# A fused attention and two-MLP kernel: a v group's load issued two slots sooner, the root moved behind the additions to x, two transposes put in one slot

### What does this kernel compute?

```python
# q, k, v: (4, 8, 576, 64); x: (4, 576, 512)
def attention(q, k, v):
    # coarse: means of 4 neighbouring rows of q, k, v, softmax attention over 144 keys, repeated 4 times
    # local: softmax attention of each query over keys nearer than 4 positions
    return repeat(sm_attn(q_d, k_d, v_d), 4) + local

def moe(x, g_ln, w_ch1, w_ch2):              # w_ch1 (512, 2048), w_ch2 (2048, 512)
    xn = (x - mean(x)) / sqrt(var(x) + 1e-6) * g_ln
    return x + relu(xn @ w_ch1) @ w_ch2

def moe2(x, mu_k, mu_r, w_k, w_v, w_r):      # w_k (512, 1024), w_v (1024, 512), w_r (512, 512)
    x_prev = x shifted by one position
    xk, xr = mu_k * x + (1 - mu_k) * x_prev, mu_r * x + (1 - mu_r) * x_prev
    return sigmoid(xr @ w_r) * (relu(xk @ w_k) ** 2 @ w_v)

out = moe2(moe(attention(q, k, v)))          # float32
```

### Which lines change?

The third v group of batches 1 to 3 is loaded at slot 21 instead of 23 (23 instead of 25 for batch 1). On GpSimd, the root of a unit's variance (`rstd_of`) takes lag 1 instead of 0, and so comes behind the additions to x (`add_y`) that stand at slot 1; its store and the load of its broadcast move from slots 1 and 9 to 3 and 10 behind the variance. The transposes of the second window's probabilities move from slot 17 to 19, where those of the third stand; the third now writes the second bank of the pair psA, and doesn't wait for the second's copy.

```diff
--- before.py
+++ after.py
@@ -72,13 +72,13 @@
     SLOTS = 2 * NF1
     LEAD = 24
     LATER = [(2, "Sd", 0), (5, "S", 0), (5, "Sd", 1), (8, "PdT", 0), (10, "PdT", 1), (11, "S", 1),
-             (13, "PT", 0), (15, "OD", 0), (15, "AV", 0), (17, "PT", 1), (19, "PT", 2), (21, "AV", 1), (24, "M", 0)]
+             (13, "PT", 0), (15, "OD", 0), (15, "AV", 0), (19, "PT", 1), (19, "PT", 2), (21, "AV", 1), (24, "M", 0)]
 
     TOGETHER = {("S", 1): (1, 2), ("AV", 1): (1, 2), ("OD", 0): (0, 1)}
 
 
     OTHERS = 4 * GU
-    SECOND = [("Sd", 1), ("AV", 0)]
+    SECOND = [("Sd", 1), ("AV", 0), ("PT", 2)]
 
     def parts_of(kind, u, n):
         return TOGETHER.get((kind, n), (n,)) if u else (n,)
@@ -87,7 +87,7 @@
 
     OWN_FIRST = [(2, "V", 0)]
 
-    ROOT_OUT, ROOT_IN = 1, 9
+    ROOT_OUT, ROOT_IN = 3, 10
     BEHIND = 2
 
     TURN = {"Tk": [(0, 1), (2, 3), (4, 5)], "Tq": [(0,), (1, 2)]}
@@ -154,7 +154,7 @@
                  ("S", 0): [("sub", 0, 0), ("norm", 0, 3)],
                  ("S", 1): [("sub", 1, 0), ("sub", 2, 0), ("norm", 1, 3), ("norm", 2, 4)],
                  ("AV", 0): [("x_sum", 0, 0)], ("AV", 1): [("x_sum", 1, 0), ("x_sum", 2, 0)],
-                 ("M", 0): [("sq_sum", 0, 2)], ("V", 0): [("rstd", 0, 0)]}
+                 ("M", 0): [("sq_sum", 0, 2)], ("V", 0): [("rstd", 0, 1)]}
 
     def work_at(table, slot):
 
@@ -165,7 +165,7 @@
     V_SUM, V_LOAD = {}, {}
     for b in range(1, B):
         behind = BEHIND if b == 1 else 0
-        for g, (s, load) in enumerate(((16 + behind, 8), (22 + behind, 17 + behind), (28 + behind, 23 + behind), (39, 31))):
+        for g, (s, load) in enumerate(((16 + behind, 8), (22 + behind, 17 + behind), (28 + behind, 21 + behind), (39, 31))):
             V_SUM[SLOTS * (2 * b - 2) + s] = (b, g)
             V_LOAD[SLOTS * (2 * b - 2) + load] = (b, g)
 
@@ -487,6 +487,10 @@
                 at = OTHERS
             return pairs[pair_at(i)][:, :, at:at + KT * cols].rearrange("p a (j c) -> p a j c", c=cols)
 
+        def turned_bank(i):
+
+            return pairs[pair_at(i)][0:RB + KB, int(shares(i)), 0:KT * ROWS]
+
         def vw_slot(w):
             return vw_first[:, w] if w < NW_U else v_win[:, (w - NW_U) % 2]
 
@@ -921,7 +925,7 @@
                 wait_bank_out(pe, i)
                 p = prob_slot("S", u, n)[0:ROWS]
                 for j in range(KT):
-                    ins = nc.tensor.transpose(pairs[pair_at(i)][0:RB + KB, 0, j * ROWS:(j + 1) * ROWS],
+                    ins = nc.tensor.transpose(turned_bank(i)[:, j * ROWS:(j + 1) * ROWS],
                                               p[:, 2 * j * RB:2 * j * RB + RB + KB], ident[0:ROWS, 0:ROWS])
                 ins.then_inc(pt_done, 1)
 
@@ -1189,7 +1193,7 @@
                     act.wait_ge(x2_made, KT * (u - 1))
                 elif u == 0 and n == 2:
                     act.wait_ge(od_done, 1)
-                copy(turned_place("PT", u, n)[0:RB + KB, 0:KT * ROWS], pairs[pair_at(i)][0:RB + KB, 0, 0:KT * ROWS]).then_inc(pt_out, 1)
+                copy(turned_place("PT", u, n)[0:RB + KB, 0:KT * ROWS], turned_bank(i)).then_inc(pt_out, 1)
 
             def od_o(u, n):
                 i = place_of["OD", u, n]
```

### What does the profiler show before the change?

How to read it: one execution, slowest core, us unless ns; L and a number is a source line. 1 busy time by engine, 2 the same in 40 slices (tenths; PEclk the granted TensorE clock), 3 DMA queues, 4 the chain that set the end, 5 groups by cost and what they waited for, 6 DMA issues and landing times.

```text
span 770.2 us, 15782 instructions
## 1 busy us (share of the span) xinstructions
PE 749.9 (97%) x6412; PEld 691.3 (90%) x6412; DVE 434.1 (56%) x815; ACT 275.2 (36%) x656; POOL 225.6 (29%) x260
## 2 busy tenths in 40 slices
PE   5799999999999999999999999999999999999998
PEld 4599999999989999999999999998888888888886
DVE  5875664444644253655354432566686675766655
ACT  5665523223223233223233231456434434333322
POOL 5166763132443223336223222004111111111101
PEclk9999999999999999999999999999999999999999
DMA  9893450220441022252011003712003011010010
GB/s 182 217 303 62 81 119 15 47 68 5 84 92 40 19 51 56 45 101 56 14 25 40 14 1 105 259 60 84 2 1 109 1 38 46 1 55 1 0 55 28
DMA packets 118103, 49.67 MB, mean 64 GB/s; under 512 B 96656, under 2 KB 107152, under 8 KB 118032
## 3 DMA queue, kind: packets, MB, share of 16 engines
q1 hardware_dynamic: 118032, 48.68, 25.0%
HBM read 39.20 MB, written 9.45 MB: 63 GB/s over the span
## 4 chain that ended last, share of the span: by engine, by line
PE 87%; SPq 5%; DVE 2%; POOL 2%; issue 1%; DMA 1%; ACT 1%; DVEq 0%; POOLq 0%; ACTq 0%
PE psH L1010 24%; PE psY L1027 22%; PE psH L1061 13%; PE psY L1082 13%; PE psA L1043 6%; SPq L565 4%; PE psA L913 2%; PE psA L944 1%; SPq L584 1%; PE psA L861 1%; PE psA L924 1%; DMA v_raw<-in_v_dram 1%; PE psA L889 1%; PE psA L874 1%; POOL x L790 1%
## 5 line engine op out<-in xcount | busy, mean ns | idle before, releaser
L1010 PE MATMUL psH<-xc_hi,w_hi 128*128 128x288 f32 x512 | 156.3, 305 | 2.4 <-DVE xc_lo L1523 2.4
L1027 PE MATMUL psY<-h_hi,w_hi 128*128 128x288 f32 x512 | 153.7, 300 | 1.9 <-DVE y_tmp L1555 1.4
L1654 DVE SCALAR_TENSOR_TENSOR h_lo<-psH,h_hi 128x288 fp32r<-128x288 f32 x128 | 58.3, 456 | 166.3 <-ACT h_hi L1347 165.8
L1010 PE MATMUL psH<-xc_lo,w_hi 128*128 128x288 f32 x512 | 151.7, 296 | 0.0
L1010 PE MATMUL psH<-xc_hi,w_lo 128*128 128x288 f32 x512 | 151.6, 296 | 0.0
L1027 PE MATMUL psY<-h_lo,w_hi 128*128 128x288 f32 x512 | 150.8, 294 | 0.0
L1027 PE MATMUL psY<-h_hi,w_lo 128*128 128x288 f32 x512 | 150.7, 294 | 0.0
L1347 ACT ACTIVATE h_hi<-psH 128x288 fp32r<-128x288 f32 x128 | 52.4, 409 | 235.0 <-PE psH L1010 235.0
L835 POOL TENSOR_TENSOR relu_k<-relu_k 128x512 f32<-128x512 f32 (+1 forms) x39 | 38.6, 991 | 244.6 <-ACT relu_k L1309 244.6
L1010 PEld LDWEIGHTS psH<-xc_hi,w_hi 128*128 128x128 f32 x512 | 96.8, 189 | 5.8 <-issue 4.6
L1027 PEld LDWEIGHTS psY<-h_hi,w_hi 128*128 128x128 f32 x512 | 96.1, 188 | 5.1 <-DVE y_tmp L1555 3.7
(11 more groups left out here) (179 smaller groups left out, 1344.0 us busy)
## 6 DMA issues: line engine op xcount, KB each, us to landing
w_raw<-in_moe_w_ch_dram SPq DMA_DIRECT2D x8, 1024.0 KB, 7.1
v_win<-in_v_dram SPq DMA_DIRECT2D x84, 56.0 KB
x_scratch<-x SPq DMA_DIRECT2D x8, 576.0 KB, 4.1
out_dram<-gate SPq DMA_DIRECT2D x17, 256.0 KB, 2.2
raw<-in_q_dram SPq DMA_DIRECT2D x112, 36.0 KB, 2.1
raw<-in_k_dram SPq DMA_DIRECT2D x96, 36.0 KB, 2.0
v_raw<-in_v_dram SPq DMA_DIRECT2D x12, 288.0 KB
x_sh<-x_scratch SPq DMA_DIRECT2D x3, 1026.0 KB, 5.7
```

The lines of the kernel that those rows point to most:

```text
L1010: ins = mm(psH[:, m % 2, 0:N], ws[a][:, kt, f * P:(f + 1) * P], xx[bb][:, kt], start=(kt == 0 and i == 0), stop=(kt == KT - 1 and i == 2))
L1027: ins = mm(psY[:, d, 0:N], ws[a][:, f, d * P:(d + 1) * P], hs[bb][:, m % 2], start=(f == 0 and i == 0), stop=(f == NF1 - 1 and i == 2))
L1654: nc.vector.scalar_tensor_tensor(out=h_lo[:, m % 2], in0=psH[:, m % 2, 0:N], scalar=0.0, in1=h_hi[:, m % 2].bitcast(F32), op0=ALU.max, op1 ...
```

### What were the times without the change?

| | |
|---|---|
| median of 3 runs | 771.04 us (770.75 to 774.77) |
| profiled execution, its own time | 772.22 us |
| its span | 770.2 us |
| TensorE busy | 749.9 us (97%) |
| VectorE busy | 434.1 us (56%) |
| ScalarE busy | 275.2 us (36%) |
| GpSimd busy | 225.6 us (29%) |
| granted TensorE clock | 9 or more tenths in every slice |

### What was predicted before the run?

TensorE was taken as all but dense, waiting at unit starts for y_tmp behind GpSimd's additions and late v. 771.0 - 3.7 (waits) - 0.2 (transposes) = 767.1, put at 767.4 us for waits returning; range 766.2 to 769.8.

### What happened to the run time?

New time over old: 0.996, so close to no change.

| | before | after |
|---|---|---|
| median | 772.69 us (11 runs, 770.75 to 774.77) | 769.21 us (11 runs, 768.73 to 770.17) |
| ratio | | 0.996, 95% interval 0.995 to 0.997 |
| span of the profiled execution | 770.2 us | 767.2 us |
| TensorE busy | 749.9 us | 747.5 us |

More runs of the kernel before on the same chip moved its median from 771.04 to 772.69 us. The change makes the kernel faster by 3.5 us, 0.45%, clear of the scatter.

What follows compares the result with a forecast made beforehand.

Steps and rivals of the forecast that it cites:

- The chain of waits: Starts of units 1, 3 and 5: late third v load, v sum, root, two additions, y_tmp, then TensorE.
- The load overtakes the queue, not just two slots: SyncE's queue: issue moves from 221.02 to 212.44, 8.6 us sooner, past windows and flips; longest wait 7.8 us.
- The wait for v goes in all three units: GpSimd in units 1, 3 and 5: its 16.7 us of waiting for v, in three places, goes.
- The root behind the additions: GpSimd: takes 0.82 us more off the chain in units 1, 3 and 5, and off the last unit's.
- the weight loads' 3.7 us of waiting: TensorE's weight loads wait 3.7 us for y_tmp in eight places; the forecast counted 3.7 us less.
- The longer root path has slots in hand, and later stages pass the gain on: Root path has over twenty slots in hand; later stages are bound by TensorE and pass the gain on.
- The merged transposes: TensorE: hardly a cost of interruption to save, as four take 0.38 us and the next product 1.60; counted 0.2 us.
- What comes back: Some of the removed wait may return at another semaphore, so 767.4 us was forecast instead of the sum's 767.1.
- The way to slower: SyncE blocks on the second group's sum, delaying windows and flips; 2 us per pair, 777 us; chance of slower 0.03.

### Why was the prediction right?

The time was forecast at 767.4 us from 771.0, 3.6 us less, and came out 3.5 us less by the medians. The measured 769.21 us lies inside the range of 766.2 to 769.8, but 1.8 us above the point, since the kernel before itself measured 772.69 us in the longer series; what was forecast well is the difference. The gain of 0.45% falls just short of 0.5%, the side to which the forecast gave a chance of 0.55. The chain of waits was as described. That the sum is out by only 0.1 us is partly luck: it had 0.2 us for the transposes that gave nothing, and 0.3 us held back without a mechanism, where 0.4 us came back by one that it did not name.

**The cause.** SyncE issues its transfers in one order, and in the kernel before the third group of v (for batches 1 to 3) stood at unit 3 behind 16 issues, loads of windows of v and of q rows for the flips, some 8.5 us of them. GpSimd works in one order too: it waited up to 7.8 us for that group, with the root and the additions to x behind it, and those additions free the y_tmp buffers that VectorE needs to empty psY for TensorE. TensorE thus lost 0.8, 1.9 and 0.7 us at the start of units 1, 3 and 5, and 0.6 at that of unit 7, where no v is waited for: there the root made up 0.33, and 0.27 stays after the change, when the additions follow each other without a gap (four in 3.11 us) and VectorE still waits for them. The change took 3.71 of these 3.98 us, and the late group of v was the larger part. With the load alone moved, the kernel took 769.93 us against 772.05 (ratio 0.9967, 0.9955 to 0.9979) and the waits at units 3 and 5 were gone, 3.2 us of waiting in all; with the load moved the other way, behind eight more flips at unit 3, that unit lost 4.7 us more and the kernel took 776.88 us.

**The load overtakes the queue, not just two slots: right.** Forecast 8.6 us sooner at unit 3, measured 9.0 (issued at 212.06 for 221.06), against a longest wait of 7.8. Reading SyncE's queue was what gave it; two slots of TensorE's order are 3.4 us and would have left GpSimd waiting.

**The wait for v goes in all three units: right.** 16.7 us of GpSimd's waiting before, none after.

**The root behind the additions: on the path, but at the last unit it took off 0.33 us and not its 0.82.** Moved alone, it gave 770.19 us against 772.05 (ratio 0.9976, 0.9966 to 0.9986), with GpSimd still waiting 16.3 us for v. Beside the load it adds only what the load leaves, 0.15 us at unit 1 and 0.33 at unit 7. Taking the weight loads' 3.7 us of waiting as the bound of both parts together, rather than adding two gains, was the step that kept the sum right: the waits removed came to 3.71 us. That the two agree so closely is chance: TensorE lost 3.98 us by the starts of its matmuls, and 0.27 of it stayed.

**The longer root path has slots in hand, and later stages pass the gain on: right.** No engine waits for the root's broadcast in either trace. From the last coarse scores to the last product the two traces take 349.10 and 348.76 us, apart by the 0.33 us of unit 7.

**The merged transposes: missed, though small.** Counted at 0.2 us; alone they gave a ratio of 1.0005 (0.9996 to 1.0014), and two undisturbed stretches of 54.4 us, with one merge in each, were the same to 0.02 us. The term should have been nothing, by rows that were there: four transposes added 0.38 us and the products behind them took their usual 1.60, so there was no cost of an interruption to merge away.

**What comes back: allowed for, not found.** The 0.3 us held back for "another semaphore" had no mechanism. There is one, of 0.4 us, at unit 1's variance, and the earlier load brings it. GpSimd's v sum no longer waits until 101.95 us but runs at 99.83, where VectorE forms `sum_lo`, the low part of a sum that the variance needs. With the load alone moved, that subtraction takes 1.52 us too; with the root alone, the transposes alone or the load moved the other way it takes its old 0.45. Both engines in the kernel before:

```profile
99.65 0.45 DVE L1508 TENSOR_TENSOR sum_lo<-xs,sum_hi 128x288 fp32r<-128x288 f32 x1
```

```profile
101.95 1.28 POOL L742 TENSOR_TENSOR v_raw<-v_raw 72x512 f32<-72x512 f32 x1 [2.35 <-DMA v_raw<-in_v_dram]
```

and after, with the matmul of the variance:

```profile
99.92 1.52 DVE L1512 TENSOR_TENSOR sum_lo<-xs,sum_hi 128x288 fp32r<-128x288 f32 x1
```

```profile
99.83 1.29 POOL L746 TENSOR_TENSOR v_raw<-v_raw 72x512 f32<-72x512 f32 x1
```

```profile
101.59 0.38 PE L953 MATMUL psA<-sum_hi,ones_r 128*128 128x288 f32 x1 [0.25 <-DVE sum_lo L1512]
```

The same subtraction takes 1.52 us instead of 0.45 and ends at 101.44, just behind GpSimd's addition (101.12); the variance's matmul waits for it. The Trainium skill, "SBUF — State Buffer", section "Who interferes with whom", says that a VectorE instruction with two SBUF inputs contends with a GpSimd instruction that reads SBUF, that their shared ports are an exclusive lock, and that the order of issue decides which of them blocks. The trace agrees: GpSimd began 0.09 us earlier, both inputs of `sum_lo` lie in SBUF, and it ended 0.32 us behind GpSimd.

**The way to slower: it began, and cost nothing.** The fear was that SyncE, at the earlier slot, would block on the sum of the second group of v, whose buffer the third needs, and hold back the loads behind. At unit 1 it did stand still, from 90.28 to 91.72 us, until GpSimd's second sum was done at 91.69. The trace has no wait of any engine for a load of flips or windows.

### What carries over to other kernels?

When one engine issues all transfers in a fixed order, measure an earlier place by what it overtakes in that queue, and not by the slots it moves. When two parts of a change shorten the same chain, bound them together by the wait of the engine that sets the end: here the parts alone removed 3.2 and 2.5 us of it in their traces, and both 3.7. And see what runs on VectorE where a GpSimd instruction is brought forward to, as an instruction of 0.45 us can become one of 1.52.

### What did the runs show of the hardware beside this?

**The first products run at a slower pace, for a time that differs between executions of the same code.** Behind the sparse first 38 us, the first products start every 0.24 us, and later ones every 0.13. When that turns varies. At 41.47 us before and after:

```profile
41.47 0.29 PE L1010 MATMUL psH<-xc_lo,w_hi 128*128 128x288 f32 x1
```

```profile
41.47 0.44 PE L1014 MATMUL psH<-xc_hi,w_lo 128*128 128x288 f32 x1
```

The rows of the granted clock from 38 to 42 us (the third number from the end) don't show it alike:

```profile
38.00:42.00 4.00, 3.78 (x18) 3.81 (x18) 3.54 (x8) 2.16 (x5) 3.38 (x3) 1.00 0.91 292
```

```profile
38.00:42.00 4.00, 4.00 (x17) 4.00 (x18) 3.54 (x7) 2.15 (x5) 3.52 (x3) 0.50 1.09 373
```

After, 0.50 is the level of 1.2 GHz; before, the row says 1.00, the level of 2.4 GHz, although the products up to 41.23 us are just as far apart. TensorE was idle for 2.44 us just ahead of the first of them in both. So these rows do not show whether the clock sets the pace here. From the first product to the end of that group the six traces took 4.53 to 5.89 us.

**The end differs too.** With the load alone moved, the last product started at 764.56 us and the span ended at 770.0, 5.4 us later; after, 763.45 and 767.2, 3.8 us. VectorE's last two instructions took 0.69 and 0.42 us in both, so some 1.7 us come behind them, where only the last stores are left; what made them longer is not shown. Start and end together are as large as the effect of one part of this change, so the span of one profile cannot tell the parts apart; medians and the waits inside a trace can.
